# An early run of layer 2's first expert between the two layers, for tokens that layer 1 passes by

## The chip, the cores and the metric

The kernel runs on one core of a Trainium2 chip. A core has five engines with instruction queues of their own: TensorE (PE, products of matrices; its weight loads are listed as PEld), VectorE (DVE), ScalarE (ACT), GpSimd (POOL) and SyncE (SP), which here only starts DMAs. They wait for one another through semaphores. The metric is the device time of one execution in microseconds; less is better.

## The reference

Attention without softmax for 4 x 8 heads, then two mixture-of-experts layers over the 2304 rows of 512 features. Cut to what matters:

```python
kv = np.einsum('bhsd,bhse->bhde', k, v); out = np.einsum('bhsd,bhde->bhse', q, kv)
x = out / sqrt(mean(out * out) + 1e-6) * g_norm           # rows: 2304 x 512
# layer 1: E = 8 experts, F = 1024
do_compute = x @ w_skip > 0                               # the others are passed by: out = x
e_idx = argmax(x @ w_gate); gate_w = softmax of it, at e_idx
y[mask] = gate_w * (relu(xc[mask] @ w1[e]) @ w2[e])       # out = x + y for the computed ones
# layer 2: all rows, capacity 576 an expert, no residual
e_idx = argmax(x @ w_gate2)                               # x is layer 1's output
out[i] = gate_w[i] * (relu(x[i] @ w1[e]) @ w2[e]) if kept, else 0
```

A row that layer 1 passes by goes into layer 2 unchanged, so its layer 2 logits are those of the attention's output.

## The kernel before

All products are done in a 32-bit form that keeps fewer bits, with every operand split into a high part (a cast, on ScalarE) and a low part (what the cast left out, a subtraction on VectorE; half of layer 1's first weights on GpSimd). A product is high x high + high x low + low x high. `split_w1` and the first statement of `up`'s loop do this for the first and second weights, chunk by chunk: `w1h`, `w1l`, `w2h`, `w2l`.

The order is fixed by hand in one program an engine:

- Attention (up to about 84 us): TensorE makes outputs for 18 tiles of 128 rows, ScalarE squares, VectorE sums (L768), scales (L778, L781), and after each three tiles sums the logits of the gates over the heads (`logit_sums`, L789). The logits are 17 columns a head and tile: 8 of layer 1, the skip score, 8 of layer 2.
- `route(L1)` on VectorE finds each token's expert and its slot in that expert's list. `place(L1)` on TensorE gives the counts (L1145 to L1149), then products of ones and the constant `ident` that keep its clock up (`keep_warm`, L1062), then the table of row numbers (L1151, L1156). VectorE writes them to `rows_of` (L869). `base_logits` (L873) sums the 8 columns of layer 2, `split_w1(0, ...)` splits the first weights, `know` (L879 to L888) works out the order of the experts, their sizes and whether any list overflows.
- Layer 1: for each expert GpSimd gathers the rows of its tokens (L494, 128 at a time), TensorE turns them (`features`, L1169) and multiplies (`up`: L1188, L1190 in layer 1, where a high and a low operand go side by side as 2n columns; L1192 to L1194 in layer 2). ScalarE and VectorE make relu and its two parts. `down_turned` (L1206, L1208) makes the turned results of layer 1, `turned_back` (L1223) turns them back along with their layer 2 logits, VectorE scales and adds (`result`, `result_logits`, L986 to L998), GpSimd scatters them to `x_dram` (L504).
- Between the layers: each engine asks whether the overflow code has to run (`overflow.run`: a wait for `known`, a load of a value, a branch around a long body). SyncE loads the logits of all rows back (L410), VectorE adds the base logits (L1034) and runs `route(L2)`, TensorE runs 70 warming products and `place(L2)`, GpSimd gathers the rows of the first two experts.
- Layer 2: sizes 352, 384, 352, 328, 312, 304, 288, 272 an expert. `down` multiplies by tile of 128 tokens against 512 columns, 24 products (L1249 to L1251), or 16 (L1235, L1237, L1240) where the last tile has at most 64 tokens and its high and low parts are stacked (the two halves are added by way of `lows`, L676 and L1050). ScalarE scales the results (`result`, L690), GpSimd scatters them.

SyncE loads the weights (2 MB a piece, L349 and L353) two experts ahead, into one of two buffers each, as soon as the split of the expert two before has freed it. The first expert (place 0) is always expert 0; the others come in the order of their counts, which suit the falling sizes.

## Time and profile before

| | |
|---|---|
| runs of the kernel | 572.80, 572.75, 570.33 us, median 572.75 |
| the profiled execution | 569.68 us |
| its span, first to last instruction | 568.0 us |
| mean granted TensorE clock | 0.975 of full speed |
| busy: PE, DVE, ACT, POOL | 94%, 57%, 49%, 29% |

The page of the profile gives the shares of the whole span. The other views are lists of instructions in order of time (start, duration, engine, line, operation, output <- inputs, and in brackets how long the engine had been idle and what released it; durations can overlap, and a line marked x6 stands for six in a row), windows (busy time of each engine in a stretch, and the granted TensorE clock), and the chain of waits, followed back from the last instruction. All times are from the start of the span.

### The profile page before, as it was taken

Reading aid. Unit: us, or ns where it says so; the run is one execution under the profiler, and the core shown is the slowest. Engines: PE = TensorE matmul, PEld = TensorE weight load, DVE = VectorE, ACT = ScalarE, POOL = GpSimd, SP = SyncE. Lnnn points to the kernel's source line nnn. Section 1 sums busy time; section 2 is a strip of 40 time slices with the busy share of each in tenths; the row PEclk is TensorE's granted clock in tenths of the full one; section 3 lists DMA queues with packets and bytes.
Section 4 is the critical chain, followed back from the end, with each engine's and each line's share of the span. In section 5 each row is a group of like instructions: output and inputs, shape, how many; then the busy total and the mean of one; then the engine's idle time right before and its main releaser. Section 6 shows DMA issues by size and latency. Waiting matters only on the chain.

```text
span 568.0 us, 10250 instructions
## 1 busy us (share of the span) xinstructions
PE 534.0 (94%) x3986; PEld 482.6 (85%) x3987; DVE 323.9 (57%) x697; ACT 278.4 (49%) x601; POOL 163.1 (29%) x163
## 2 busy tenths in 40 slices
PE   7689999999999999998689999999999999999992
PEld 7577779899999999998688989898897979798981
DVE  0115999868868878877264535446262736555420
ACT  1018962567658757765004534445353535455521
POOL 6002662352362363344121021130311313030101
PEclk9798998999999999999988999999999999999997
DMA  8996332797657767640129852555536164410000
GB/s 265 394 411 235 159 130 77 229 395 284 244 188 247 257 210 270 215 151 20 26 44 334 303 213 57 207 193 167 200 110 250 52 219 160 168 59 23 14 18 15
DMA packets 46805, 102.43 MB, mean 180 GB/s; under 512 B 11531, under 2 KB 11531, under 8 KB 46752
## 3 DMA queue, kind: packets, MB, share of 16 engines
q1 hardware_dynamic: 39328, 86.23, 42.4%
q0 software_dynamic: 5536, 15.41, 8.4%
q8 instruction: 35, 0.57, 0.4%
q10 hardware_dynamic: 1888, 0.07, 0.2%
q14 instruction: 18, 0.15, 0.1%
HBM read 89.70 MB, written 13.51 MB: 182 GB/s over the span
## 4 chain that ended last, share of the span: by engine, by line
PE 81%; DVE 8%; DMA 4%; issue 2%; ACT 1%; SPq 1%; POOL 0%; POOLq 0%; DVEq 0%; ACTq 0%
PE bank L1206 8%; PE bank L1188 8%; PE bank L1249 7%; PE bank L1193 7%; PE bank L1192 7%; PE bank L1194 7%; PE bank L1251 7%; PE bank L1250 7%; PE bank L1169 4%; PE bank L1208 3%; PE bank L1190 3%; PE bank L1223 3%; DMA vin<-in_v 3%; PE bank L1073 3%; PE bank L1116 2%
## 5 line engine op out<-in xcount | busy, mean ns | idle before, releaser
L953 DVE TENSOR_TENSOR w2l<-w2raw,w2h 128x512 fp32r<-128x512 f32 x128 | 88.4, 691 | 38.5 <-ACT w2h L637 37.1
L504 POOL DMA_INDIRECT out_rows<-yrow,rows_of x24 | 25.5, 1063 | 207.2 <-ACT yrow L690 196.3
L1192 PE MATMUL bank<-xt,w1h 128*128 128x352 f32 (+6 forms) x256 | 79.5, 311 | 0.0
L1193 PE MATMUL bank<-xt,w1h 128*128 128x352 f32 (+6 forms) x256 | 79.5, 311 | 0.0
L1194 PE MATMUL bank<-xt,w1l 128*128 128x352 f32 (+6 forms) x256 | 79.3, 310 | 0.0
L637 ACT CAST w2h<-w2raw 128x512 fp32r<-128x512 f32 x128 | 78.4, 613 | 0.0
L1206 PE MATMUL bank<-hx,w2h 128*128 128x384 f32 (+5 forms) x256 | 69.3, 353 | 0.6 <-DVE yt L974 0.6
L1188 PE MATMUL bank<-xt,w1h 128*128 128x384 f32 (+5 forms) x256 | 68.6, 351 | 0.3 <-DVE xt L1005 0.3
L616 ACT CAST w1h<-w1raw 128x1024 fp32r<-128x1024 f32 x64 | 64.7, 1053 | 0.0
L1249 PE MATMUL bank<-w2h,hx 128*128 128x512 f32 (+2 forms) x160 | 64.4, 403 | 0.0
L1251 PE MATMUL bank<-w2h,hx 128*128 128x512 f32 (+2 forms) x160 | 63.1, 394 | 0.0
L1250 PE MATMUL bank<-w2l,hx 128*128 128x512 f32 (+2 forms) x160 | 63.1, 394 | 0.0
L470 POOL TENSOR_TENSOR w1l<-w1raw,w1h 128x1024 fp32r<-128x1024 f32 x16 | 38.9, 2451 | 83.7 <-ACT w1h L616 83.7
L937 DVE TENSOR_TENSOR w1l<-w1raw,w1h 128x1024 fp32r<-128x1024 f32 x48 | 58.1, 1240 | 7.4 <-ACT w1h L616 7.4
L1190 PE MATMUL bank<-xt,w1l 128*128 128x192 f32 (+5 forms) x256 | 61.6, 241 | 0.0
L1208 PE MATMUL bank<-hx,w2l 128*128 128x192 f32 (+5 forms) x256 | 61.5, 240 | 0.0
L494 POOL DMA_INDIRECT rows<-x_dram,rows_of x40 | 46.2, 1154 | 39.5 <-DVE rows_of L869 27.9
L947 DVE SCALAR_TENSOR_TENSOR hx<-bank,hx 128x256 fp32r<-128x256 f32 (+3 forms) x96 | 33.8, 379 | 35.5 <-ACT hx L634 35.3
L634 ACT ACTIVATE hx<-bank 128x352 fp32r<-128x352 f32 (+6 forms) x64 | 28.3, 442 | 51.3 <-PE bank L1194 51.1
L690 ACT ACTIVATE yrow<-bank,gslot 128x512 f32<-128x512 f32 (+2 forms) x20 | 13.8, 688 | 74.7 <-PE bank L1251 74.7
L1208 PEld LDWEIGHTS bank<-hx,w2l 128*128 128x128 f32 x256 | 48.9, 191 | 0.0
L1190 PEld LDWEIGHTS bank<-xt,w1l 128*128 128x128 f32 x256 | 48.9, 191 | 0.0
(149 smaller groups left out, 1009.0 us busy)
## 6 DMA issues: line engine op xcount, KB each, us to landing
w1raw<-in_moe_w SPq DMA_DIRECT2D x16, 2048.0 KB, 9.1
w2raw<-in_moe_w SPq DMA_DIRECT2D x16, 2048.0 KB, 9.4
x_dram<-xa SPq DMA_DIRECT2D x6, 792.0 KB, 3.3
qin<-in_q SPq DMA_DIRECT2D x4, 1152.0 KB, 14.5
kin<-in_k SPq DMA_DIRECT2D x3, 1152.0 KB, 17.7
vin<-in_v SPq DMA_DIRECT2D x3, 1152.0 KB, 18.7
kin<-in_k SPq DMA_DIRECT2D x2, 576.0 KB, 5.7
vin<-in_v SPq DMA_DIRECT2D x2, 576.0 KB, 6.9
```

The lines of the kernel that those rows point to most:

```text
L637: A.copy(w2h[:, f, :], w2raw[g % 2][:, f, :]).then_inc(w2_hi, 1)
L953: V.tensor_tensor(w2l[:, f, :], w2raw[g % 2][:, f, :], w2h[:, f, :].bitcast(F32), ALU.subtract)\
L1188: T.matmul(HID[f % 3][:, 0:2 * n].rearrange("p (s n) -> p s n", s=2), w1h[:, c, cols], xt[:, :, c, 0:n], start=(c == 0), stop=False)
L1190: last = T.matmul(ps, w1l[:, c, cols], xth[:, c, 0:n], start=False, stop=(c == KC - 1))
L1192: T.matmul(ps, w1h[:, c, cols], xth[:, c, 0:n], start=(c == 0), stop=False)
L1193: T.matmul(ps, w1h[:, c, cols], xtl[:, c, 0:n], start=False, stop=False)
L1194: last = T.matmul(ps, w1l[:, c, cols], xth[:, c, 0:n], start=False, stop=(c == KC - 1))
L1206: T.matmul(Y[d % 2][:, 0:2 * n].rearrange("p (s n) -> p s n", s=2), w2h[:, f, cols], ht[:, :, f, 0:n], start=(f == 0), stop=False)
L1208: last = T.matmul(Y[d % 2][:, 0:n], w2l[:, f, cols], hth[:, f, 0:n], start=False, stop=(f == FC - 1))
L1249: T.matmul(Y[r % 2][0:n, :], high, w2h[:, f, :], start=(f == 0), stop=False)
L1250: T.matmul(Y[r % 2][0:n, :], high, w2l[:, f, :], start=False, stop=False)
L1251: last = T.matmul(Y[r % 2][0:n, :], low, w2h[:, f, :], start=False, stop=(f == FC - 1))
```

## The change

- Layer 2's logits of the attention's output are known before layer 1 (`logit_sums` now sums all 17 columns, `base_logits` goes away). `route(L1)` works on both sets of logits, and beside layer 1's eight lists it makes a ninth: the tokens that layer 1 passes by and whose layer 2 expert is expert 0. The first 192 of them (`EARLY`) form the early run; `early_tokens` marks them as handled, and `route(L2)` leaves them out.
- The layer 2 gate weight of the passed-by rows is stored with that of layer 1 (`store_weights(1)` writes two columns).
- The early run is gathered after layer 1's sixth expert, its rows are turned at the end of layer 1's last `up`, and its `up` stands on all engines right behind layer 1's last turning back, ahead of the overflow question. It is paired as layer 1's (2n columns), with hidden sums in the banks `TR[0]`, `TR[1]`, `Y[1]`. Its split of the second weights is whole: ScalarE casts three chunks ahead, and all eight low parts are on VectorE, one ahead of each hidden sum.
- Its `down` stands around `route(L2)`'s TensorE steps: six products before the offsets, eighteen between offsets and table, the stacked second tile behind the table. The 70 warming products (35 calls) and the ten behind the offsets go away, the 22 behind the table become 8.
- Layer 2's first expert has 192 columns instead of 352 in the table of sizes and is paired too. It uses the split weights of the early run.
- GpSimd scatters the early run's first tile ahead of the wait for the layer 2 lists and its second tile between the gathers of the first and second expert.
- The zeroing of rows beyond capacity moves to the end of the kernel; VectorE works out which they are (`drops`) behind `know(L2)`.
- SyncE, VectorE and TensorE load the value for the overflow question ahead of the waits for the scatters where there are such waits.
- The code of all engines now goes over a list of `Run` objects, with the same order of the rest.

The diff, cut to its core:

```diff
-    L2 = Layer(E, [352, 384, 352, 328, 312, 304, 288, 272], CAP, w1b, w2b, E * L1.nt)
...
+    L2 = Layer(E, [192, 384, 352, 328, 312, 304, 288, 272], CAP, w1b, w2b)
+    EARLY = 192
+    runs = []
+    for e in range(E):
+        runs.append(Run(L1, e, L1.sizes[e], runs))
+    early = Run(L2, 0, EARLY, runs, early=True)
+    runs.append(early)
+    for e in range(E):
+        runs.append(Run(L2, e, L2.sizes[e], runs))
+    runs1, runs2 = runs[:E], runs[E + 1:]
...
-    lgb, lgd = const("lgb", [NT, E]), lg[:, :, 0:E]
...
+    lgb, lgd = lg[:, :, SETS:SETS + E], lg[:, :, 0:E]
...
+            def ask(self, L):
+                self.eng.wait_ge(known, 1 if L is L1 else 2)
+                return self.eng.value_load(L.over_most[0:1, 0:1], min_val=0, max_val=N)
+            def run(self, L, part, most):
                 eng = self.eng
-                eng.wait_ge(known, 1 if L is L1 else 2)
-                with eng.If(eng.value_load(L.over_most[0:1, 0:1], min_val=0, max_val=N) > 0):
+                with eng.If(most > 0):
...
+        def hid_ps(x, f):
+            return (TR[0], TR[1], Y[1])[f % 3] if x.early else HID[f % 3]
...
+                cols = 2 if n == 1 else 1
                 for a in range(NT // J):
-                    sp.dma_start(token_rows(x_dram)[:, a, :, WCOL], weight[:, a * J:(a + 1) * J],
+                    sp.dma_start(token_rows(x_dram)[:, a, :, WCOL:WCOL + cols], weight[:, a * J:(a + 1) * J, 0:cols],
...
+                if x.e + 3 <= E:
+                    nxt = runs[x.e + 3]
+                    pool.wait_ge(t_done, x.groups0 + x.groups)
+                    if nxt.early:
+                        pool.wait_ge(known, 1)
+                    gather(nxt)
+            overflow.run(L1, overflow_rows, overflow.ask(L1))
+            scatter(early, 0)
+            pool.wait_ge(placed, 2)
+            pool.wait_ge(w_out, 16 * (NT // J) * 2)
+            gather(runs2[0])
+            for t in range(1, len(early.tiles)):
+                scatter(early, t)
+            gather(runs2[1])
+            for x in runs2:
+                for t in range(len(x.tiles)):
+                    scatter(x, t)
+                if x.e + 2 < E:
+                    pool.wait_ge(t_done, x.groups0 + x.groups)
+                    pool.wait_ge(gslot_sb, x.slots + len(x.tiles))
+                    gather(runs2[x.e + 2])
...
+                ahead = 3 if x.early else 0
+                for f in range(ahead):
+                    w2_high(f)
                 for f in range(FC):
+                    if x.fresh and f + ahead < FC:
+                        w2_high(f + ahead)
...
+            up(early)
             exps(2)
+            result(early, 0)
+            lows_beside(early)
+            result(early, 1)
...
-                last = V.tensor_reduce(lg[:, tiles, :], glt[:, tiles, :, 0:E + 1].rearrange("p t h c -> p t c h"), AX.X,
+                last = V.tensor_reduce(lg[:, tiles, 0:GH], glt[:, tiles, :, :].rearrange("p t h c -> p t c h"), AX.X,
...
+                    V.scalar_tensor_tensor(pick[:, E, :], sh[:, :, 1, 0], 0.0, passed[:], ALU.is_equal, ALU.mult)
...
+                steps.then(V.tensor_reduce(se[:, :, 0:gs], ex[:, :, 0:gs, :], AX.X, ALU.add))
+                steps.then(V.tensor_scalar(se[:, :, 0:gs], se[:, :, 0:gs], EPS_PROBS, None, ALU.add))
+                V.reciprocal(weight[:, :, 0:gs], se[:, :, 0:gs]).then_inc(weighted, 1)
...
-            def base_logits():
-                V.tensor_reduce(lgb[:], glt[:, :, :, E + 1:GH].rearrange("p t h c -> p t c h"), AX.X, ALU.add)\
-                    .then_inc(lgb_sb, 1)
...
+            def early_tokens():
+                V.tensor_copy(early_rows_of[:], tab_ps[:, E * L1.nt:SETS * L1.nt])
+                V.tensor_scalar(early_count[:], cnt_ps[:, E:SETS], float(EARLY), None, ALU.min)
+                steps.then(V.tensor_tensor(by_half(upto[:]), by_half(incl[:, E, :]), offs_of(E), ALU.add))
+                steps.then(V.scalar_tensor_tensor(handled[:], upto[:], float(EARLY), pick[:, E, :], ALU.is_le, ALU.mult))
+                V.tensor_scalar(upto[:], upto[:], float(EARLY), None, ALU.min)
+                steps.then(V.scalar_tensor_tensor(emin2[:], handled[:].unsqueeze(2).to_broadcast([P, NT, E]), float(BIG),
+                                                  emin[:], ALU.mult, ALU.add))
+            def drops():
+                steps.then(V.tensor_tensor(by_half(drop[:]), by_half(incl[:, 0, :]), offs_of(0), ALU.add))
+                steps.then(V.tensor_tensor(drop[:], drop[:], upto[:], ALU.add))
+                V.tensor_copy(full_count[:], cnt_ps[:, 0:E])
+                steps.then(V.tensor_tensor(handled[:], handled[:], pick[:, 0, :], ALU.add))
+                steps.then(V.scalar_tensor_tensor(drop[:], drop[:], float(CAP), handled[:], ALU.is_gt, ALU.mult))
+                steps.then(V.tensor_tensor(full_count[:, 0:1], full_count[:, 0:1], early_count[:], ALU.add))
+                steps.then(V.scalar_tensor_tensor(drop[:], rs[:], float(CAP), drop[:], ALU.is_ge, ALU.max))
+                V.tensor_reduce(L2.most[:], full_count[:], AX.X, ALU.max)
+                V.tensor_reduce(worst[:, 0:1], full_count[:], AX.X, ALU.max)
+                steps.then(V.tensor_scalar(drop[:], drop[:], float(-BIG), float(BIG), ALU.mult, ALU.add))
+                steps.then(V.tensor_scalar(worst[:, 0:1], worst[:, 0:1], float(-CAP), None, ALU.add))
+                V.tensor_tensor(dropped[:], drop[:], tok[:], ALU.max)
+                steps.then(V.tensor_reduce(worst[:, 1:2], L2.over[:], AX.X, ALU.max))
+                V.tensor_reduce(late[:], worst[:], AX.X, ALU.max).then_inc(dropped_sb, 1)
...
+                    if x.fresh:
+                        dve.wait_ge(w2_hi, FC * g + f + 1)
+                        V.tensor_tensor(w2l[:, f, :], w2raw[g % 2][:, f, :], w2h[:, f, :].bitcast(F32), ALU.subtract)\
+                            .then_inc(w2_lo, 1)
...
+            route(L1)
             split_w1(0, range(KC))
             know(L1)
+            early_tokens()
...
+            result_logits(runs1[-1])
+            up(early)
+            for w in range(2):
+                dve.wait_ge(y_out[w], 16 * (early.r0 // 2))
+            overflow.run(L1, overflow_math, overflow.ask(L1))
+            dve.wait_ge(lgd_in, 16 * (NT // J))
+            steps.then(V.tensor_tensor(lgd, lgd, lgb, ALU.add))
+            route(L2)
+            know(L2)
+            drops()
+            add_lows(early)
...
+            turned_back(runs1[-1], runs1[-1])
+            up(early)
+            overflow.run(L1, overflow_products, overflow.ask(L1))
+            down(early, 0, range(0, 2))
+            offsets(L2)
+            down(early, 0, range(2, FC))
+            table(L2)
+            down(early, 1)
+            keep_warm(HID[1], 8)
             for half in range(2):
+                features(runs2[0], half)
...
```

## Rows read from the trace of the kernel before

**Rows 1.** The page, busy time of each engine over the span
```profile
PE 534.0 (94%) x3986; PEld 482.6 (85%) x3987; DVE 323.9 (57%) x697; ACT 278.4 (49%) x601; POOL 163.1 (29%) x163
```

**Rows 2.** Windows: length, busy of PE, PEld, DVE, ACT, POOL, clock, DMA, GB/s
```profile
105.03:114.43 9.40, 9.40 (x65) 9.29 (x65) 7.77 (x20) 7.40 (x20) 0.57 (x1) 1.00 0.94 317
...
271.63:303.76 32.13, 24.59 (x187) 23.94 (x187) 14.99 (x49) 2.93 (x9) 7.98 (x8) 0.89 0.31 72
286.70:289.50 2.80, 2.80 (x16) 2.80 (x14) 2.70 (x6) 0.00 (x0) 0.00 (x0) 0.50 0.38 3
303.76:337.08 33.32, 33.32 (x184) 29.46 (x183) 16.20 (x24) 14.22 (x28) 2.03 (x2) 1.00 0.81 299
```

**Rows 3.** Chain of waits (start, us, what): 114 us, and between the layers
```profile
114.43 1.70 PE bank L1169 x8
...
278.67 3.26 DMA lg<-x_dram
...
289.54 2.25 PE bank L1156 x18
...
292.28 0.36 DVE rows_of L869
...
296.14 3.22 DMA rows<-x_dram,rows_of
```

**Rows 4.** In order of time, PE, layer 2's first two experts
```profile
319.05 0.82 PE L1169 MATMUL bank<-ident,rows 128*128 128x128 f32 x6
...
325.28 0.82 PE L1169 MATMUL bank<-ident,rows 128*128 128x128 f32 x6
...
337.08 0.34 PE L1192 MATMUL bank<-xt,w1h 128*128 128x384 f32 x1
```

**Rows 5.** In order of time, DVE, low parts of first weights
```profile
327.90 2.36 DVE L937 TENSOR_TENSOR w1l<-w1raw,w1h 128x1024 fp32r<-128x1024 f32 x2 [0.31 <-ACT w1h L616]
```

**Rows 6.** In order of time, DVE, layer 1's first expert
```profile
112.16 0.69 DVE L953 TENSOR_TENSOR w2l<-w2raw,w2h 128x512 fp32r<-128x512 f32 x1
...
113.30 0.69 DVE L953 TENSOR_TENSOR w2l<-w2raw,w2h 128x512 fp32r<-128x512 f32 x1
...
115.84 0.36 DVE L947 SCALAR_TENSOR_TENSOR hx<-hs,hx 128x192 fp32r<-128x192 f32 x1 [0.16 <-ACT hx L634]
```

**Rows 7.** In order of time, PE, between the layers
```profile
273.73 8.08 PE L1062 MATMUL bank<-ones,ident 128*128 128x128 f32 x70 [2.10 <-issue]
284.62 0.40 PE L1145 MATMUL bank<-incl,tri 128*128 128x16 f32 x2 [2.82 <-DVE incl L824]
```

**Rows 8.** In order of time, POOL, gathers ahead of each layer
```profile
96.35 1.10 POOL L494 DMA_INDIRECT rows<-x_dram,rows_of  x1 [10.30 <-DVE rows_of L869]
97.76 1.73 POOL L494 DMA_INDIRECT rows<-x_dram,rows_of  x1 [0.31 <-issue]
...
294.82 1.02 POOL L494 DMA_INDIRECT rows<-x_dram,rows_of  x1 [0.30 <-issue]
```

**Rows 9.** In order of time, PE, first rows of layer 1 turned
```profile
101.67 1.92 PE L1169 MATMUL bank<-ident,rows 128*128 128x128 f32 x8 [0.23 <-DMA rows<-x_dram,rows_of]
```

**Rows 10.** In order of time, DVE, the expert list of layer 2
```profile
292.85 0.22 DVE L879 TENSOR_TENSOR tmp<-by_place,lane 128x64 f32<-128x64 f32 x1
...
294.72 0.16 DVE L888 TENSOR_REDUCE over_most<-over 128x1 int32<-128x8 f32 x1
```

**Rows 11.** DMA issues of 300.16 and 302.54: KB, us to landing
```profile
rows<-x_dram,rows_of POOLq DMA_INDIRECT x1, 7.1
...
w1raw<-in_moe_w SPq DMA_DIRECT2D x1, 2048.0 KB, 18.1
```

**Rows 12.** Chain of waits, in the attention and behind routing
```profile
55.56 0.53 DVE lg L789
...
61.62 0.53 DVE lg L789
...
95.53 1.99 DVE lgb L873
```

717 lines of the change are left out of this document (356 added, 361 removed).

## The prediction

> **What bounds the kernel now.** I read the page first: TensorE counts as busy for 94% of the span [rows 1]. So only two things can shorten this kernel: fewer product columns, or fewer stretches in which TensorE does nothing that the result needs. The busy share hides the second kind, as warming products count as busy. So the next view is the windows by stage, and the place to look is the one between the layers. From the last product of layer 1 (271.63) to the first of layer 2 (303.76) 32.1 us pass [rows 2]; 24.6 of them count as busy, nearly all with warming. The chain of waits there names what sets the time: the load of the logits (3.26 in flight), VectorE's routing steps, the table (from 289.54), VectorE's row numbers (292.28 to 292.64), the gather (3.22 for its last piece) [rows 3]. The next stage, layer 2's first expert with 352 columns, takes 33.3 us of dense TensorE work [rows 2].
>
> **What the change does to that.** It splits those 33.3 us. Tokens that layer 1 passes by keep their rows, so their layer 2 expert is known before layer 1; up to 192 of the first expert's form an early run whose products go into the 32.1 us. What is left of that expert has 192 columns. Both lists fit: by the reference's arithmetic on its inputs layer 2's first expert has 308 tokens, 148 passed by and 160 not, so neither overflow path runs.
>
> **Layer 2's first expert.** Now: up products 303.76 to 319.05, 15.3 us, two turnings of some 0.62, and 72 down products in the rest, (33.3 - 15.3 - 1.2) / 72 = 0.233 each [rows 2, 4]. After: the up products are paired as in layer 1 with 192 tokens, where they took 9.4 us (the window from 105.03) [rows 2]. The down products are 24 for the first tile and 16 for the stacked second, of the same 512 columns. So 9.4 + 1.2 + 40 x 0.232 = 19.9: 13.4 less.
> A new edge stands behind it. VectorE ends the split of the next expert's first weights (330.26) 4.98 us after TensorE turns that expert's second half (325.28) [rows 4, 5]. Before, 11 us of products covered it; now 0.62 + 3.70 do, so 0.65 comes out as a wait. Stage: 20.5.
>
> **The middle, on the clock of this trace, the front left out.** Turning the early rows adds eight transposes to layer 1's last expert, 1.7 us [rows 3]. Turning back then ends at 273.3, and VectorE's last layer 1 result some 1.3 later (an estimate for four short steps), at 274.6. TensorE's early up products run at once, 9.4 us to 282.7; they use the turning banks and Y1 and wait for no reader of the turned-back sums. VectorE is slower: a chunk's low part of the second weights, sum and low part of the hidden values take 1.14 (112.16 to 113.30) [rows 6]. Eight chunks and the last relu end at 284.2, by the same pattern (112.16, the sixth chunk, to 116.20, 4.04, put behind 0.9 and four times 1.14). All three kinds are on VectorE and the waiting logits are queued behind them. Then comes the branch around the overflow code. VectorE took it inside a wait before, so no row shows it; the nearest is TensorE's, 2.10 with nothing to wait for [rows 7]. I take 1.5, with 0 and 2.1 as ends: routing starts at 285.7. The logits themselves land at 281.93 + 1.7 - 0.3 = 283.3 (SyncE asks before its wait now), so VectorE's early run is what is late next. Routing is 3.7 late.
> TensorE does six early down products, waits for the counts, and puts 18 more (4.2 us) between offsets and table. The table must follow them. Before, the offsets began at 284.62 and the table at 289.54, behind VectorE's one-hot matrices [rows 3, 7]. Offsets of 1.06 plus 4.2 is 5.3 against 4.92: 0.3 is lost at the full clock. But the clock fell to half (1.2 GHz) for 2.8 us after TensorE had sat idle for 2.82 [rows 2, 7]. The same place now has the branch of 2.1 and a wait of 2.2, with 1.4 of products between. I expect the fall again, and now under products that matter: half of 2.8 is 1.4. I take 1.5 for table and clock together; ends 0.3 and 3.3. Row numbers: 292.64 + 3.7 + 1.5 = 297.8.
> The gather has two pieces instead of three. The second left POOL at 294.82 + 0.34, so 5.4 to 5.7 after the row numbers it has landed: 303.2 [rows 3, 8]. From landing to first product took 3.1 for 192 tokens (101.67 to 104.75; the product stood at 105.03, behind VectorE) [rows 2, 9], so the first expert starts at 306.3. VectorE runs beside. Nine steps of the expert list took 2.0, 0.23 a step [rows 10]; they are eight now (1.8), and fourteen new ones for dropped tokens take 3.2; the early low halves add 0.7, and ScalarE's early result, 0.7, stands ahead of its feature casts. That gives 306.0, hidden by 0.3 only.
> POOL's queue: the second expert's gather now stands behind the early run's second scatter, which waits for that result. Its three pieces are issued at 306.3, 307.7 and 309.0; one that met a weight load took 7.1 to land [rows 11]: 316. TensorE wants the rows at 306.3 + 9.4 = 315.7. I take 0.7 of wait, 0 to 3 as ends.
> The second expert starts at 306.3 + 20.5 + 0.7 = 327.5, against 337.08 [rows 4]: **9.6 less**.
>
> **The front.** Layer 2's base logits are now summed with the others, 17 columns instead of 9, six times. A group of 216 elements took 0.53, the separate sum of 1152 took 1.99 [rows 12]: 1.56 ns an element, so 192 more cost 0.30, six times 1.8. Nothing hides that, as the chain itself runs through each of these sums, 6.06 apart [rows 12]; ends 0.5 and 2.3. Ahead of the counts the second set of logits doubles two steps (0.15 each) and adds two small ones: 0.6. Behind them sums of exponents and a ninth set: 0.45. These two are estimates from step lengths of 0.2 to 0.4 and their share by element. The separate sum goes away, yet what comes next isn't 2 us earlier: in its place VectorE splits the first weights at once, beside POOL's first gather. POOL's issue took 1.10 beside the sum and 1.73 beside the split [rows 8]; two issues beside the split are about 0.9 later, and with 0.3 of slack ahead of the first product (above) 0.6 is lost. The six steps for the early tokens take 1.3 in place of the 1.99. Front: 1.8 + 0.6 + 0.45 + 0.6 = **3.45 more**; ends 1.5 and 4.5.
> The Trainium skill (SBUF — State Buffer, "SBUF: two separate sides") says that VectorE, in an operation with two operands in SBUF, and GpSimd hold a shared pair of ports exclusively, the loser blocked for the whole operation. It speaks against taking the sum away, and the 1.73 of the trace agrees in kind. By that rule each of two issues could lose a whole split, and the front would be some 1.4 longer.
>
> **The end.** The same expert and the same stacked tile are last. SyncE and VectorE ask for the overflow ahead of their last wait: 0.3 less, ends 0 and 0.6.
>
> **Sum.** -9.6 + 3.45 - 0.3 = -6.4. The profiled execution had 569.68 (span 568.0), which gives 563.3. It was 3.1 below the median of the runs; the middle of all four executions is 571.4, and 571.4 - 6.4 = **565.0**. About 0.5% (2.9 us) is what a measurement of this kernel can tell from no change, so faster means below 569.9.
>
> **Rivals.** *The costs are at their low ends* (front 1.9 less, branch 1 less, no fall of the clock, rows in time): 6.4 + 1.9 + 1.0 + 1.2 + 0.7 = 11.2 less at most; half of that beyond the forecast gives 562.6, all of it 560.2. For it: front work may slip beside ScalarE. Against: VectorE is the chain in both places. 0.18.
> *The middle gives it back*: table and clock at 3.3, rows 3 late, front 4.5: 6.4 - 1.8 - 2.3 - 1.05 leaves 1.25, 570.2. For it: two idle stretches close together, a longer POOL queue. 0.14.
> *Slower: the second expert's gather stands behind the weights.* The second weights' split is done early, so four loads of 2 MB stand in a row at 304 to 307. Of three in a row the last landed 18.1 after its issue [rows 11], about 6 each, so a fourth lands near 328. If the gather moved only behind them, TensorE would turn its rows at 328 in place of 316.4, 11.6 beyond what I took: 6.4 less becomes 5.2 more, 576.6. It decides from 6.4 of extra wait, rows landing at 322.8. Against it: the piece that met the loads before landed 7.1 after its issue, ahead of them all [rows 11]. 0.06.
> *The change doesn't do what it says*, the lists are wrong in number and the overflow path runs: tens of us more. The counts above speak against it. 0.01.
> The forecast has 0.61.
>
> **Range and chances.** 560.5 to 570.3 leaves out the slower cases and the far end of the first rival. Faster 0.83 (forecast, first rival, a part of the second), same 0.10, slower 0.07.
>
> **What would show it.** Layer 1's first up product stands near 108.5 instead of 105.03. VectorE's addition of the logits starts about 1.5 after its last early low part, later than the logits land. The first expert's stage lasts 20 to 21. A front under 2, or a middle that gains over 11, speaks for the first rival. If TensorE waits over 3 us for the second expert's rows, POOL's queue is what I had wrong.

## The result, and the profile after

| | before | after |
|---|---|---|
| median of 20 runs each, us | 571.68 (569.34 to 573.89) | 568.28 (564.12 to 572.07) |
| profiled execution's span, us | 568.0 | 564.5 |
| mean granted clock in it | 0.975 | 0.968 |

The ratio is 0.9937, 95% interval [0.9913, 0.9960]. The change gains 3.4 us (0.6%); the prediction said 6.4 and 565.0, with a range (560.5 to 570.3) that holds 568.28. The two profiled executions differ by 3.5, so the steps can be read from them. One profiled execution further down, that of the run on the position of the code, was disturbed and 8.3 us over the median of its kernel; nothing but one gap is read from it.

The page of the kernel after, span and busy time, against [rows 1]:

```profile
span 564.5 us, 10213 instructions
...
PE 530.3 (94%) x3912; PEld 476.6 (84%) x3913; DVE 333.6 (59%) x756; ACT 285.1 (51%) x627; POOL 165.3 (29%) x165
```

TensorE's share is the same 94% as before. The page can't tell where the time went; the windows can.

Windows of the kernel after (length, busy time of PE, PEld, DVE, ACT and POOL, granted clock, DMA share, GB/s), against [rows 2]: layer 1's first up products, last turning back to layer 2's first up product, the wait for the counts, the work behind the counts, the first expert of layer 2:

```profile
108.19:117.58 9.39, 9.39 (x65) 9.28 (x65) 7.83 (x20) 7.39 (x20) 0.00 (x0) 1.00 0.99 366
273.29:312.08 38.79, 32.88 (x185) 28.44 (x185) 26.75 (x91) 12.06 (x32) 8.86 (x9) 0.89 0.21 46
286.10:290.15 4.05, 0.00 (x0) 0.00 (x1) 2.94 (x11) 0.45 (x2) 0.00 (x0) 0.92 0.00 0
290.15:298.20 8.05, 8.05 (x27) 6.72 (x28) 6.52 (x19) 0.00 (x0) 0.00 (x0) 0.61 0.14 3
312.08:333.26 21.18, 20.61 (x119) 18.07 (x118) 12.40 (x32) 11.55 (x30) 1.61 (x2) 0.97 1.02 391
```

The last line is the gain: the first expert takes 21.18 us where it took 33.32 [rows 2]. The third and fourth are the loss: TensorE waits 4.05 us for the counts and then works for 8.05 us at a granted clock of 0.61, most of it at half (1.2 GHz).

The chain of waits after (start, us, what), from VectorE's counts to the rows, against [rows 3]:

```profile
289.64 0.47 DVE incl L897
290.15 0.61 PE bank L1248 x2
...
292.02 0.63 PE bank L1349
292.65 0.43 PE bank L1350
...
298.39 0.70 ACT yrow L754
299.14 2.73 issue
302.08 0.44 POOL out_rows L551
302.52 0.86 issue
303.39 1.05 POOL rows L543
304.74 3.13 DMA rows<-x_dram,rows_of
```

Two things in it were in no step of the prediction. An early down product takes 0.43 where it takes 0.23 at the full clock. And 2.73 us of "issue" on GpSimd stand between ScalarE's early result and the scatter (out_rows), behind which the gather waits; the row numbers were there at 301.34.

In order of time, TensorE, kernel after (start, us, engine, line, operation, idle time before it):

```profile
284.51 0.42 PE L1349 MATMUL bank<-w2h,hx 128*128 128x512 f32 x1
...
290.15 0.61 PE L1248 MATMUL bank<-incl,tri 128*128 128x16 f32 x2 [4.06 <-DVE incl L897]
...
307.92 0.99 PE L1272 MATMUL bank<-ident,rows 128*128 128x128 f32 x4 [1.85 <-DMA rows<-x_dram,rows_of]
...
333.26 0.42 PE L1294 MATMUL bank<-xt,w1h 128*128 128x384 f32 x1 [0.56 <-issue]
```

The first early down product follows the early up products with no gap, so TensorE's branch cost nothing here. The last line is the wait ahead of the second expert that was forecast at 0.65. VectorE's two steps in order of time show where routing starts and what that wait was for:

```profile
287.49 0.31 DVE L1138 TENSOR_TENSOR lg<-lg 128x144 f32<-128x144 f32 x1 [0.80 <-DMA lg<-x_dram]
...
330.80 2.36 DVE L1038 TENSOR_TENSOR w1l<-w1raw,w1h 128x1024 fp32r<-128x1024 f32 x2 [0.30 <-ACT w1h L678]
```

The two loads of the logits were issued from 282.25 on, and their last packet ended at 286.3, before VectorE's last early values (286.68). So the 0.80 is VectorE's branch, and the split ends at 333.16, 0.10 ahead of the product.

**Where 3.5 us came from.** Each line is the length in the trace of before and of after:

| stretch | before | after | difference | forecast |
|---|---|---|---|---|
| first mean square to last sum of logits | 37.38 | 39.20 | +1.82 | +1.8 |
| to layer 1's counts | 3.02 | 3.27 | +0.25 | +0.6 |
| to its row numbers | 7.23 | 7.63 | +0.40 | +0.45 |
| to its first up product | 9.50 | 9.62 | +0.12 | +0.6 |
| to the addition of layer 2's logits | 176.93 | 179.30 | +2.37 | +3.7 |
| to layer 2's counts | 2.61 | 2.61 | 0 | 0 |
| to its row numbers | 8.06 | 11.24 | +3.18 | +1.5 |
| to the start of the first gather | 0.80 | 2.05 | +1.25 | 0 |
| to the first rows turned | 5.98 | 4.53 | -1.45 | -1.4 |
| to the first up product | 4.35 | 4.16 | -0.19 | -1.25 |
| first expert of layer 2 | 33.32 | 21.18 | -12.14 | -12.1 |
| the rest | 230.9 | 231.2 | +0.3 | -0.3 |

The front is +2.6, the middle -7.0, the rest +0.3 (0.1 of it in the experts up to the last scatter, 0.2 behind that); another 0.57 is a later first mean square (47.90 and 48.47), which the change doesn't touch.

### The profile page after: what moved, and what is told of

The parts are those of the page before. It is cut to its first block, busy times and chain, and to the rows that moved or that the text cites. A ratio compares the mean times of both kernels' runs of the same rounds, so it can differ in the third digit from the quotient of the medians.

```text
span 564.5 us, 10213 instructions
## 1 busy us (share of the span) xinstructions
PE 530.3 (94%) x3912; PEld 476.6 (84%) x3913; DVE 333.6 (59%) x756; ACT 285.1 (51%) x627; POOL 165.3 (29%) x165
## 4 chain that ended last, share of the span: by engine, by line
PE 82%; DVE 8%; DMA 4%; issue 2%; ACT 1%; SPq 0%; POOL 0%; DVEq 0%; POOLq 0%; ACTq 0%
PE bank L1290 10%; PE bank L1308 9%; PE bank L1349 7%; PE bank L1351 6%; PE bank L1350 6%; PE bank L1294 6%; PE bank L1295 6%; PE bank L1296 6%; PE bank L1272 5%; PE bank L1292 4%; PE bank L1310 4%; PE bank L1325 3%; PE bank L1175 3%; DMA vin<-in_v 3%; PE bank L1218 2%
## 5 line engine op out<-in xcount | busy, mean ns | idle before, releaser
L1290 PE MATMUL bank<-xt,w1h 128*128 128x384 f32 (+5 forms) x320 | 87.9, 355 | 0.2 <-DVE xt L1104 0.2
L1292 PE MATMUL bank<-xt,w1l 128*128 128x192 f32 (+5 forms) x320 | 78.0, 244 | 0.0
L1294 PE MATMUL bank<-xt,w1h 128*128 128x384 f32 (+6 forms) x224 | 69.3, 309 | 0.6 <-issue 0.6
L1295 PE MATMUL bank<-xt,w1h 128*128 128x384 f32 (+6 forms) x224 | 69.2, 309 | 0.0
L1296 PE MATMUL bank<-xt,w1l 128*128 128x384 f32 (+6 forms) x224 | 69.1, 308 | 0.0
L1349 PE MATMUL bank<-w2h,hx 128*128 128x512 f32 (+2 forms) x152 | 62.3, 410 | 0.0
L1292 PEld LDWEIGHTS bank<-xt,w1l 128*128 128x128 f32 x320 | 61.5, 192 | 0.0
L1290 PEld LDWEIGHTS bank<-xt,w1h 128*128 128x128 f32 x320 | 60.6, 189 | 0.3 <-issue 0.3
L1350 PE MATMUL bank<-w2l,hx 128*128 128x512 f32 (+2 forms) x152 | 60.7, 399 | 0.0
L1351 PE MATMUL bank<-w2h,hx 128*128 128x512 f32 (+2 forms) x152 | 60.7, 399 | 0.0
L1308 PEld LDWEIGHTS bank<-hx,w2h 128*128 128x128 f32 x256 | 48.1, 188 | 0.2
L1048 DVE SCALAR_TENSOR_TENSOR hx<-bank,hx 128x256 fp32r<-128x256 f32 (+3 forms) x88 | 29.5, 366 | 28.6 <-ACT hx L697 28.4
```

The source lines that it names most:

```text
L1290: T.matmul(hidden[:, 0:2 * n].rearrange("p (s n) -> p s n", s=2), w1h[:, c, cols], xt[:, :, c, 0:n], start=(c == 0), stop=False)
L1292: last = T.matmul(ps, w1l[:, c, cols], xth[:, c, 0:n], start=False, stop=(c == KC - 1))
L1294: T.matmul(ps, w1h[:, c, cols], xth[:, c, 0:n], start=(c == 0), stop=False)
L1295: T.matmul(ps, w1h[:, c, cols], xtl[:, c, 0:n], start=False, stop=False)
L1296: last = T.matmul(ps, w1l[:, c, cols], xth[:, c, 0:n], start=False, stop=(c == KC - 1))
L1308: T.matmul(Y[d % 2][:, 0:2 * n].rearrange("p (s n) -> p s n", s=2), w2h[:, f, cols], ht[:, :, f, 0:n], start=(f == 0), stop=False)
```

## Experiments

Ratios are against the kernel before on the same chip. Three groups shared one each: the first four runs, the next four (with the changed kernel itself among them), and the last four. The changed kernel was run again only on the second chip, so in the other two groups a run is set against its ratio of 0.9933 to 0.9937. Each of the calls that `keep_warm` is asked for is listed as two products: 14 calls are 28 warming products.

### The clock between the layers

```diff
             down(early, 0, range(0, 2))
+            keep_warm(HID[1], 14)
             offsets(L2)
...
-            keep_warm(HID[1], 8)
+            keep_warm(HID[1], 14)
```

> The changed kernel with 14 more calls of warming products (28 products, some 3.2 us) ahead of layer 2's offsets, where TensorE sat idle for 4.06 us, and 14 instead of 8 behind the table. Theory 1 (the clock): the idle stretch is what sends the clock to half from 289.8 to 296.3, and under it run the offsets and half of the eighteen early products, so the table ends 3.2 us later against the counts than before the change. With TensorE kept busy, from the counts being ready to the row numbers takes about 8.3 us instead of 10.9, and from the landing of the rows to the first up product 3.1 instead of 4.2: 3 to 4 us less in all, ratio to the kernel before about 0.987. Theory 2 (the clock falls whatever TensorE does here, or the eighteen products are in the way by their number alone): both stretches keep within 0.5 us, ratio 0.993 to 0.995; if the warming products run past the counts, slower.

563.0 us, ratio 0.9860 [0.9823, 0.9897]. TensorE in order of time in this run:

```profile
288.04 3.29 PE L1164 MATMUL bank<-ones,ident 128*128 128x128 f32 x28
292.25 0.40 PE L1248 MATMUL bank<-incl,tri 128*128 128x16 f32 x2 [0.92 <-DVE incl L897]
...
307.23 0.99 PE L1272 MATMUL bank<-ident,rows 128*128 128x128 f32 x4 [0.58 <-DMA rows<-x_dram,rows_of]
```

The idle time ahead of the offsets fell from 4.06 to 0.92, the first offsets product takes 0.40 where it took 0.61, and from counts to row numbers it is 8.39 us in place of 11.24. The 0.33 that are left against before (8.06) are about the 0.3 that the prediction gave for the full clock. From the first turned rows to the first up product it is 3.66 in place of 4.16. With the idle time filled, the stretch that had lost 3.18 ran at the full clock (granted 1.00). The 14 calls behind the table aren't what gave the 0.5 at the first up product: the next run has 8 there and shows the same 3.66.

### GpSimd's scatter

```diff
-            scatter(early, 0)
             pool.wait_ge(placed, 2)
...
             gather(runs2[0])
-            for t in range(1, len(early.tiles)):
+            for t in range(len(early.tiles)):
```

> The changed kernel with the early run's first scatter behind the first expert's gather instead of ahead of the wait for the row numbers (the warming products between the first turnings use another bank, as the early result's bank is no longer known to be free). Theory 1 (POOL's queue): the scatter was issued at 302.08 though its result was ready at 299.09, and stands 1.3 us in front of the gather, which so left POOL 2.4 us after the row numbers (300.99 + 0.35 to 303.39 + 0.35) against 1.2 before the change. Without it the gather leaves 1.2 after the row numbers: 1.3 us less. Theory 2 (POOL is late for another reason, a 2.73 us stretch in which its sequencer records nothing): the gather itself then takes that wait and leaves 2 or more after the row numbers: no change within 0.4 us.

The run also sends the warming products between the first turnings to another bank, as the early result may still lie in theirs. 563.96 us, ratio 0.9868 [0.9833, 0.9902]. The first gather starts 0.81 us behind the row numbers in place of 2.05, so the order of GpSimd's queue costs 1.24. From counts to row numbers it stays 11.20: these two losses are separate. A third one isn't: TensorE's idle time ahead of the first rows falls from 1.85 to 0.68, and from the first turned rows to the first up product it is 3.66 at the full clock, as in the run before. From the addition of the logits to the second expert it is 43.57 us against 45.77, 2.2 less and not 1.24; the run before has 41.87, 3.9 less.

### VectorE's early run

```diff
+                        cols = slice(0, 8 if x.early and f % 2 else D)
-                        V.tensor_tensor(w2l[:, f, :], w2raw[g % 2][:, f, :], w2h[:, f, :].bitcast(F32), ALU.subtract)\
+                        V.tensor_tensor(w2l[:, f, cols], w2raw[g % 2][:, f, cols], w2h[:, f, cols].bitcast(F32), ALU.subtract)\
```

> The changed kernel with 504 of 512 columns left out of the early run's second-weight low parts in the odd chunks (four of the eight operations, about 2.4 us of VectorE; these low parts stay those of the expert before, which the expert after the early run uses as well). Theory 1, of the prediction: VectorE's early run is what starts layer 2's routing late, by 1.3 us or more over the landing of the logits. Then the addition of the logits starts 1 to 2 us sooner relative to VectorE's last layer 1 result (now 10.6 us behind it) and the whole kernel is 1 us faster at least. Theory 2: the logits themselves land at about 286.5 and their wait ends at the same time (the trace names their DMA for the last 0.8 us), TensorE's own 9.4 us of early up products pace the low parts of the hidden values, and taking work from VectorE saves 0.7 us at most.

565.23 us, ratio 0.9893 [0.9865, 0.9922]. VectorE's last result of layer 1 to its addition of the logits: 10.28 us against 10.62. Four of the eight low parts went from 0.67 to some 0.15, 2.1 us of VectorE's work, and 0.34 came out. In order of time, VectorE, in this run:

```profile
280.26 0.14 DVE L1056 TENSOR_TENSOR w2l<-w2raw,w2h 128x8 fp32r<-128x8 f32 x1
280.78 0.36 DVE L1062 TENSOR_TENSOR hs<-bank,hpart 128x192 f32<-128x192 f32 x1 [0.37 <-ACT hpart L707]
```

Where VectorE is quicker it waits for the next hidden chunk. In the changed kernel it has no idle time there and takes 1.20 us a chunk:

```profile
280.67 0.34 DVE L1061 TENSOR_TENSOR hs<-bank,hpart 128x192 f32<-128x192 f32 x1
...
281.87 0.34 DVE L1061 TENSOR_TENSOR hs<-bank,hpart 128x192 f32<-128x192 f32 x1
```

TensorE's up products take 1.16 (9.25 for eight, in both kernels). With half the low parts gone VectorE is down to TensorE's 1.16. So VectorE sets the pace, but all low parts on it cost the routing some 0.3, as TensorE stands right behind.

The time fell by more than that, a ratio 0.0044 under the change's (2.5 us, with intervals that overlap a little). By its time alone theory 1's mark of 1 us is met, and this profile, the slowest of the six executions, doesn't explain it: the middle is 45.88 against 45.77. The idle time ahead of the offsets is 3.71 in it in place of 4.06 and counts to row numbers 9.96 in place of 11.24, but the first product and the first expert give that back at a lower clock (4.62 and 22.21). What the other five gained stays open.

### The joint sums alone, in the kernel before

```diff
-    lg = const("lg", [NT, E + 1])
+    lg = const("lg", [NT, GH])
...
-                last = V.tensor_reduce(lg[:, tiles, :], glt[:, tiles, :, 0:E + 1].rearrange("p t h c -> p t c h"), AX.X,
+                last = V.tensor_reduce(lg[:, tiles, :], glt[:, tiles, :, :].rearrange("p t h c -> p t c h"), AX.X,
...
-            base_logits()
```

> The kernel before with one part of the change alone: the 17 columns of logits are summed together, six times, and the separate sum of layer 2's base logits goes away. Theory 1, of the prediction: each joint sum is 0.35 us longer and lies in the chain, 2.1 us, and the separate sum's 2.0 us buy back only 0.3 to 0.5 ahead of layer 1's first product, as the gathers of POOL then run beside the split: layer 1 starts 1.5 to 2 us later, ratio 1.003. Theory 2: the 2.0 us that go pay for it, layer 1 starts within 0.5 us of before, ratio 1.000, and the front's cost in the changed kernel is that of its longer routing alone.

574.4 us, ratio 1.0052 [1.0028, 1.0076]. First mean square to last sum: 39.24 us against 37.38, and to layer 1's first up product 59.73 against 57.13. This part alone, without anything that uses it, makes the front 2.6 us longer, where 1.5 to 2 were expected. The sums are 1.86 of that. From the row numbers to the first up product it is 10.42 in place of 9.50, and there TensorE idled for 2.17 ahead of the first rows in place of 0.23 and then made its first up products at half clock. So most of that 0.92 goes with the clock, and the whole change, whose front is also 2.6 longer, has only 0.12 of it.

### The changed kernel again, and three mends that reach into the front

> The changed kernel itself, once more, on the chip on which the next three runs are made. Every theory expects the ratio already measured, 0.991 to 0.996 of the kernel before, and in its profile the two lengths that the next runs move: about 11.2 us from the end of layer 2's counts (incl) to its row numbers (rows_of), and about 2.05 us from the row numbers to the start of the first row gather. It is here so that the other runs are compared with the change on their own chip.

566.78 us, ratio 0.9933 [0.9901, 0.9964]; 11.14 us from counts to row numbers, 2.05 to the gather.

```diff
-            keep_warm(qt_ps[0], 30)
+            keep_warm(qt_ps[0], 42)
...
-            keep_warm(Y[0], 22)
+            keep_warm(Y[0], 28)
```

> The change, with more warm-up products in layer 1 alone: 42 in place of 30 ahead of the offsets and 28 in place of 22 behind the table. Theory 1 (after the change TensorE idles 1.08 us ahead of layer 1's offsets and again ahead of the row numbers, since VectorE reaches both later, and in some executions the granted clock falls to half there and the first up products of layer 1 are slow, as in the profile of the run with half the low parts, where they began 10.8 us behind the row numbers against 9.6): the time is 0.5 to 1.5 us under the control's and the up products start 9.6 us or less behind the row numbers. Theory 2 (the clock of the front is not at stake): the same time as the control to 0.3 us.

568.84 us, ratio 0.9947 [0.9927, 0.9968]: not faster, against what theory 1 expected; the median is 2 us over the control's, within the intervals. TensorE, and VectorE's counts and row numbers of layer 2, in order of time in this run:

```profile
88.74 5.08 PE L1164 MATMUL bank<-ones,ident 128*128 128x128 f32 x44
93.65 0.29 PE L1248 MATMUL bank<-incl,tri 128*128 128x18 f32 x2
...
290.29 0.47 PE L1349 MATMUL bank<-w2h,hx 128*128 128x512 f32 x1 [2.77 <-DVE hx L1048]
...
292.99 0.61 PE L1248 MATMUL bank<-incl,tri 128*128 128x16 f32 x2 [0.76 <-DVE incl L897]
...
292.47 0.46 DVE L897 TENSOR_TENSOR_SCAN incl<-mask,pick 128x144 f32<-128x144 f32 x1
...
303.40 0.35 DVE L944 TENSOR_REDUCE rows_of<-spread 128x24 int32<-128x192 f32 x1
```

The counts were ready at 92.15, the offsets begin at 93.65. Twelve calls are 24 products of 0.12, 2.9 us, put in for an idle time of 1.08. So the dose was wrong and the run tells nothing against the theory. The line at 290.29 is new: a gap of 2.77 between its early up and down products that the change itself hasn't. It is the layout that the prediction had, a branch of 2 to 3 us, six products, then a wait. The offsets run at half clock all the same (0.61 for 0.40), and from counts to row numbers it is 10.82 us: 2.76 more than before, with only 0.76 of idle time right ahead of the offsets.

```diff
+            keep_warm(HID[1], 14)
             offsets(L2)
...
-                        split_w1(x.g + 1, range(half * KC // 2, (half + 1) * KC // 2))
+                        split_w1(x.g + 1, (range(KC), range(0))[half] if x.e == 0 else range(half * KC // 2, (half + 1) * KC // 2))
```

(with the two edits of the front, the 14 calls behind the table and the scatter of the second run)

> The change with all mends at once: more warm-up products in both layers' routings, the early run's scatter behind the first row gather, and all eight splits of the third expert's first weights issued in the first half of the second expert. If each term of the sum stands by itself, they add up: 2.9 us of the table at half clock (11.2 to about 8.3 from counts to row numbers), 1.2 us of the gather, 0.6 us of the wait ahead of the second expert's up products, 0.5 to 1 us of the front: 5 to 6 us under the control, a ratio of about 0.984 against the kernel before. The rival: the mends hide one another (the gather that starts earlier waits for something else, or the splits in one half hold up the up results), and it is no faster than the run with warm-up products alone, about 0.986 to 0.988.

565.83 us, ratio 0.9892 [0.9867, 0.9917], 1 us under the control in place of 5 to 6: near the rival's number. But not its mechanism. TensorE in order of time:

```profile
289.42 0.77 PE L1348 MATMUL bank<-w2h,hx 128*128 128x512 f32 x1 [2.89 <-DVE hx L1047]
...
292.12 3.39 PE L1163 MATMUL bank<-ones,ident 128*128 128x128 f32 x28
295.35 0.29 PE L1247 MATMUL bank<-incl,tri 128*128 128x16 f32 x2
```

The counts were ready at 291.98. The gap of 2.89 pushed the early down products and the 28 warming ones behind them, and the offsets came 3.37 late. Elsewhere the terms held: the gather started 0.81 behind the row numbers, and the first expert took 19.81 with no wait behind it.

### The kernel before with more warm-up

```diff
-                keep_warm(Y[0], 22)
+                keep_warm(Y[0], 22 if L is L1 else 33)
...
-            keep_warm(TR[0], 35)
+            keep_warm(TR[0], 46)
```

> The kernel before, with more warm-up products in layer 2's routing alone (46 in place of 35 ahead of the offsets, 33 in place of 22 behind the table). It leaves out the change. Theory 1 (in the kernel before as well the clock has fallen in part by the first expert of layer 2, where 4.35 us lay between the landing of the rows and the first up product): the time is 0.7 to 1.5 us below before, and the warm-up products would pay without the change. Theory 2 (the clock costs only what the change did to the routing): no difference, within 0.3 us.

572.99 us, ratio 1.0015 [0.9993, 1.0037]: no gain, as theory 2 said. The dose was too large at both places. From the turned rows to the first up product it is 3.77 in place of 4.35. But the offsets start 1.27 behind the counts (0.05 before), which makes counts to row numbers 8.83 in place of 8.06, and the products behind the table run on until the rows are turned, which makes gather to turned rows 7.23 in place of 5.98. So more warming doesn't pay in the kernel before at this dose. A dose that fits wasn't tried, and 0.6 of clock was there to be had before the change as well.

### The three mends in layer 2 alone

The edits of the scatter, of the warm-up between the layers and of the splits, without those of layer 1.

> The change with the three mends in layer 2 alone: 14 warm-up products ahead of the offsets and 14 behind the table, the early run's scatter behind the first row gather, all eight splits of the third expert's first weights in the first half of the second expert. Layer 1 is left as the change has it. Theory A (the run with all mends fell short since the added products of layer 1 overran the counts, and since TensorE's early down products stood 2.9 us late there, so that the 14 products ahead of the offsets overran too): without the products of layer 1 the terms add up, the row numbers stand about 8.4 us behind the counts, the first row gather starts 0.8 us behind them, the wait ahead of the second expert's up products is under 0.1 us, and the ratio is 0.981 to 0.986. Theory B (the mends hide one another): 0.988 or more.

561.95 us, ratio 0.9820 [0.9787, 0.9854]: theory A. TensorE in order of time:

```profile
92.52 0.40 PE L1247 MATMUL bank<-incl,tri 128*128 128x18 f32 x2 [1.08 <-DVE incl L896]
...
93.44 4.55 PE L1163 MATMUL bank<-ones,ident 128*128 128x128 f32 x24
...
295.10 0.40 PE L1247 MATMUL bank<-incl,tri 128*128 128x16 f32 x2 [0.93 <-DVE incl L896]
...
332.76 0.34 PE L1293 MATMUL bank<-xt,w1h 128*128 128x384 f32 x1
```

Counts to row numbers 8.38, gather 0.81 behind them, first expert 19.82 with nothing waited for. From the addition of the logits to the second expert it is 40.32 us against 45.77, and the terms add up: table 2.86, GpSimd 1.24, first up product 0.55, first expert 1.36, less 0.56 for turning the rows later (28 warming products ran until 309.33, past the landing). The 3.9 and 2.2 of the runs with one mend each don't add up, as each of them brought back the same 0.5 ahead of the first up product and some of the first expert's clock. The second line is a loss in front: the 24 warming products behind layer 1's offsets take 4.55 where they take 2.92 at the full clock.

### Code position

```diff
-            keep_warm(qt_ps[0], 20)
+            keep_warm(qt_ps[0], 38)
```

> The change with 18 more warm-up products at the very start, where TensorE waits 4.96 us for the first values anyway: the same number of added instructions in TensorE's stream as in the two runs with more warm-up in layer 1, but none in the routings. Theory A (in those two runs the gap of 2.8 to 2.9 us between TensorE's early up and down products is the fetch of its code behind the branch around the overflow path, which shows or not by where the branch stands in the stream): the gap is there, 2.5 to 3 us, where the change itself has none, with an instruction fetch in it. Theory B (it comes from the clock or from what VectorE does): no gap. Either way the time is the change's to 0.5 us, since the counts come later than the gap ends.

TensorE in order of time, the one line read from this profile:

```profile
293.56 0.76 PE L1349 MATMUL bank<-w2h,hx 128*128 128x512 f32 x1 [2.88 <-DVE hx L1048]
```

The gap is there, and an instruction fetch of TensorE's queue falls into its first microsecond (between 291.0 and 291.5; the up products end at 290.7). Eighteen more calls (36 products) at the very start, 270 us ahead, do what the same number in layer 1 did. So where the code stands decides on the gap. That the gap is a fetch is less sure: in the changed kernel a packet of that queue falls between 284.0 and 284.5, just ahead of the first down product (284.51), and there is no gap. The time was 564.8 us, ratio 0.9866 [0.9838, 0.9893], not the change's own to 0.5 us but 0.7% below the control's ratio on another chip. The runs' mean granted clock was 0.978 to 0.980 against 0.962 to 0.974 of the control. Why the kernel is faster with the gap stays open. That the gap moves the six early products up against the counts is no sufficient reason: it does so in the run with warm-up in the front too, which had 10.82 from counts to row numbers and was no faster.

### The base logits on GpSimd

```diff
-                last = V.tensor_reduce(lg[:, tiles, 0:GH], glt[:, tiles, :, :].rearrange("p t h c -> p t c h"), AX.X,
-                                       ALU.add)
+                cols = GH if n == NCH - 1 else E + 1
+                last = V.tensor_reduce(lg[:, tiles, 0:cols], glt[:, tiles, :, 0:cols].rearrange("p t h c -> p t c h"),
+                                       AX.X, ALU.add)
...
+                if t % CHUNK == CHUNK - 1 and t < NT - 1:
+                    pool.wait_ge(o_free, t + 1)
+                    tiles = slice(t + 1 - CHUNK, t + 1)
+                    part, n, heads = glt[:, tiles, :, E + 1:GH], t // CHUNK, NH // 2
+                    while heads >= 1:
+                        to = part[:, :, 0:heads, :] if heads > 1 else lg[:, tiles, E + 1:GH].unsqueeze(2)
+                        last = G.tensor_tensor(to, part[:, :, 0:heads, :], part[:, :, heads:2 * heads, :], ALU.add)
+                        heads //= 2
...
```

> The change with the base logits of the first five groups of three tiles summed by GpSimd, in three additions each, in place of VectorE's joint sum of 17 columns; the sixth group stays joint. VectorE's five sums fall back from 0.88 to about 0.53 us. If VectorE's sums are what the change costs in front, the last sum ends 5 x 0.35 = 1.75 us sooner behind the first mean square (39.2 to 37.5) and the time falls by as much, a ratio of about 0.990 against before. The rival: GpSimd's additions, between its multiplications of tiles, hold up VectorE's own operations or its release of the tiles, and 1 us or less is left.

563.83 us, ratio 0.9850 [0.9821, 0.9879]. First mean square to last sum 37.52 against 39.20: 1.68 of the expected 1.75. The ratio was expected at 0.990; the rest of the gain is in the middle, 43.50 from the addition of the logits to the second expert against 45.77, as in the run with the scatter behind the gather. GpSimd in order of time:

```profile
300.58 1.00 POOL L565 DMA_INDIRECT out_rows<-yrow,early_rows_of  x1 [19.77 <-ACT yrow L768]
302.79 1.05 POOL L557 DMA_INDIRECT rows<-x_dram,rows_of  x1 [1.21 <-DVE rows_of L960]
```

Here the scatter still stands ahead of the gather and costs nothing: it starts on ScalarE's result, and the gather 0.81 behind the row numbers. In the changed kernel GpSimd's instruction queue has a packet between 300.0 and 300.5, inside the 2.73 us of "issue"; here there is none between 290.0 and 303.0. The scatter starts 0.86 behind ScalarE's result here and 2.99 to 3.01 behind it in the six kernels that keep both the change's GpSimd code and its order. So the 1.24 was most likely a fetch of code, which the instructions added ahead of it moved elsewhere; a run made for that alone there was not.

### All together

> Both together: the three mends in layer 2 and the base logits on GpSimd. If each term stands by itself: the run with the mends in layer 2 less what GpSimd's sums give, together 6 to 6.5 us under the changed kernel, a ratio of 0.977 to 0.983 against before. If it is no better than the run with the mends alone, GpSimd's share of the front was hidden or given back.

561.22 us, ratio 0.9806 [0.9777, 0.9834], the fastest. TensorE in order of time:

```profile
89.97 0.40 PE L1263 MATMUL bank<-incl,tri 128*128 128x18 f32 x2 [0.76 <-DVE incl L912]
...
90.89 2.92 PE L1179 MATMUL bank<-ones,ident 128*128 128x128 f32 x24
...
328.03 0.34 PE L1309 MATMUL bank<-xt,w1h 128*128 128x384 f32 x1
```

The second expert starts at 328.03 against 333.26 after and 337.08 before. The last sum is at 37.51 from the first mean square, counts to row numbers 8.39, gather 0.80. With the sums on GpSimd the idle time ahead of layer 1's offsets is 0.76, and its products run at the full clock up to the row numbers. It is 0.14% under the run with the mends alone, less than the intervals; in spans of the middle the two agree (40.33 and 40.32 us), so a difference would be the front's. The sums had promised 1.7 of it; 0.7 came out in the medians.

## Why the prediction was right in direction and missed in size

**Right, with what it measured.** The products of the first expert: with the full clock and no edge behind them they take 19.82 in the run with the mends in layer 2, for 19.9. The edge that the shorter stage uncovers: 0.56 for 0.65, and gone in the run that issues the splits sooner. GpSimd's queue for the second expert: three pieces issued from 309.03 landed by 318.7, before TensorE turned them at 321.94, so the rival in which they stand behind the weights is refuted. VectorE's work beside the gather stayed hidden: it ended at 306.10, 1.8 us ahead of the first turned rows. (The 306.0 that the prediction gave for it is some 2 us more than the terms it lists add up to.) The front as a whole was 2.6 for 3.45, the joint sums 1.82 of it; the second set of logits cost 0.25 ahead of the counts, not 0.6, and GpSimd's first gathers beside VectorE's split 0.12, not 0.6.

**Right by luck.** The whole stage of the first expert came out at 21.18 for 21.2, but by two errors that cancel: the 0.7 of wait for the second expert's rows was 0, and the products took 0.8 more, 0.5 of it in the up products, which began at half clock. The joint sums came out at 1.82 for 1.8, but each is 0.35 longer (0.88 for 0.53), not 0.30; of the 2.1 that six of them make 0.3 was hidden, where the prediction said that nothing hides them.

**The step that was sized wrong: the table and the clock.** I took 1.5 where 3.18 was measured. I had seen the fall of the clock in the trace before and carried over its length, half of 2.8 us. Here the half clock lasted some 6.5 us (289.8 to 296.3), under the offsets and ten of the eighteen early products. With the idle time of 4.06 filled, 2.85 of the 3.18 came back. That the idle time was one piece, where I had forecast a branch of 2.1 and a wait of 2.2 around the six products, isn't what made it dear: with a gap of 2.77 at the branch and a wait of 0.76 it was 2.76 (the run with warm-up in the front). So the length of the fall couldn't be taken over from another stretch, and no run shows what sets it. The range for the term (0.3 to 3.3) held it; the value taken was wrong.

**The step that was missing: GpSimd's order at the first gather.** I looked at the queue for the second expert only. The first gather stands behind the early run's first scatter as well, 1.25 late. Its cause isn't the scatter's length but the 2.73 us in front of it, most likely an instruction fetch, which no view of the trace before could place.

**Landing to first product: 3.1 forecast, 4.16 measured.** I took layer 1's value, where the clock was full. Between the layers it was half again from 310 to 313; before, it was 4.35. At the full clock it is 3.66 (warm-up products, or the scatter behind) or 3.61 (all mends of layer 2). So about half of the error is the clock; the other half, that 3.1 was too short a model at any clock, I can't name a cause for.

**VectorE's early run: 3.7 forecast, 2.37 measured, an error on the good side.** Turning the early rows costs 0.72, not 1.7, as TensorE had been waiting 0.27 and 0.56 for VectorE there and no longer does. The branch costs 0.80, not 1.5. VectorE did set the pace, as forecast, at 1.20 a chunk for 1.14, but with TensorE at 1.16 right behind: 0.34 of 2.1 us came out when half the low parts were taken away.

**The sum.** 1.7 (table and clock), 1.25 (GpSimd) and 1.05 (first product) less 1.35 (VectorE) are 2.65, the 2.6 by which the middle gained 7.0 and not 9.6. The front returns 0.85, the later first mean square takes 0.57, and the end, +0.3 for -0.3, takes 0.6. Together 2.9: 6.4 forecast, 3.5 in the two profiles. Of the 0.3 for asking ahead at the end nothing is seen: from the last scatter to the end it is 8.2 us for 8.0. The 568.28 lies nearer to the second rival's 570.2 than to the forecast of 565.0. Of that rival the table and clock came true (3.18 for its 3.3); its late rows and its dear front did not.

**Less than settled.** With the changed kernel's front, where 1.06 to 1.08 us of idle time stand ahead of layer 1's offsets, the stretch from the offsets to the row numbers had a granted clock of 0.98 or 0.99 in three profiles (after, control, scatter behind) and of 0.79 or 0.80 in three (warm-up, half the low parts, mends in layer 2): 20.5 and 22.5 us from the last sum to the first up product. Where that idle time was 0.18 to 0.77 (before, the joint sums, GpSimd's sums, and others) none of five was that low (0.94 to 1.00). Behind the row numbers the clock was lower in all of these eleven (0.79 to 0.92). These 2 us would be part of the spread of the change's runs, 564.1 to 572.1, which go with their mean granted clock (0.974 the fastest, 0.962 to 0.966 the slowest). By the 0.12 of a warming product four or five more calls would fill the gap, an estimate; that dose was not tried.

The Trainium skill (SBUF — State Buffer, "SBUF: two separate sides") has the rule that the prediction cited, of the ports that VectorE and GpSimd share; the prediction's estimate by it was a front 1.4 longer. GpSimd's two issues took 1.26 and 1.83 beside the split, for 1.10 and 1.73 before [rows 8], and the whole stretch grew by 0.12. The trace doesn't agree with that price: the stretch holds four splits of some 1.16, and the two issues together grew by 0.26, so no whole split was lost. It doesn't speak against the rule itself, as an issue may meet a split midway.

## What to carry to other kernels

Work that goes into an idle stretch moves the idle time, and TensorE's clock may fall behind it, under work that now matters: redo the list of waits for the stretch as it will be, and ask of each product behind a wait at which clock it will run. Filling costs as much as idling when the dose is wrong: twelve calls for a gap of 1.08 us pushed the offsets 1.5 us behind the counts, and a fill that is placed by one layout is late in another. And of every queue that the change puts something into, walk through what stands ahead of each transfer on the path, the first as well as the one that worries you.

## What was not expected of the hardware

**What a branch costs depends on where its code stands.** TensorE's branch around the overflow path took 2.10 in the trace before [rows 7], nothing in the changed kernel, and 2.77, 2.89 and 2.88 in the three kernels with 18 more calls (36 products) somewhere ahead of it. VectorE's took 0.80 or 0.81 in all changed kernels. GpSimd's stretch of "issue" (2.73 us) was there in six of them and gone in one with more code ahead. The page shows the fetches as instruction queues:

```profile
q8 instruction: 34, 0.56, 0.4%
...
q14 instruction: 19, 0.16, 0.1%
```

A packet of q8 falls in each of TensorE's three long gaps and one of q14 in GpSimd's; but a packet of q8 also falls near the branch in the changed kernel, without a gap. q8 has 34 packets with 0.56 MB, some 16 KB each; q14 has 19 with 0.16, some 8 KB each. The Trainium skill (Advanced Engine Details and Errata, "ISA Cache") says that an engine's instruction cache has lines of 16 KB, 256 instructions each. The trace agrees with that size for q8's packets, not for q14's. That the position of the code decides is shown by the run with the shifted code; that it does so by the place of the branch and its target in such a line is argued. Its section "Control Flow Timing" puts a compare-and-branch at some 108 ns, which none of the stalls above comes near; TensorE's branch in the changed kernel has no gap at all.

**The same idle time, two outcomes.** In the front, 1.06 to 1.08 us of idle time ahead of layer 1's offsets was followed by the half clock in three of six profiles. The Trainium skill (TensorE: Matmul & The Clock Gate, "What's actually happening") says that the same kernel warms up differently from run to run. The traces agree in kind: it is the same stretch of the same code, in kernels that differ only behind it, 2.92 or 4.55 us for 24 warming products.
